# Idle-time matrix products, a reordered first chunk and sums kept in PSUM, in a fused delta-rule attention and two-layer feed-forward kernel

## The chip, the cores and the metric

The kernel runs on one core of one Trainium2 chip. Its engines each work through their own list of instructions and wait for each other by semaphores: PE (TensorE, matrix products), DVE (VectorE), ACT (ScalarE), POOL (GpSimd) and SP (SyncE, which here only starts DMA transfers). The metric is the device time of one execution in microseconds (us); the time before is the median of three runs.

## The reference

Three stages follow one another. A delta-rule attention walks over 768 positions for 4 x 8 heads; two feed-forward blocks follow on 3072 tokens, the first with a softplus, the second with h*cos(h).

```python
k_n = k / (np.linalg.norm(k, axis=-1, keepdims=True) + 1e-06)
for t in range(S):                                   # S = 768, head_dim 48
    y[:, :, t] = einsum('bhd,bhde->bhe', q[:, :, t], state)
    v_old = einsum('bhde,bhd->bhe', state, kt)
    state = state + bt * einsum('bhd,bhe->bhde', kt, vt - v_old)
...
h = x @ w_in                                         # 384 -> 2048
g = np.maximum(h, 0.0) + np.log1p(np.exp(-np.abs(h)))
x = g @ w_out                                        # 2048 -> 384
...
h = x @ w_in2
return (h * np.cos(h)) @ w_out2
```

## The kernel before, in words

The positions are cut into six chunks of 128 (two halves of 64, "step 0" and "step 1" of a chunk). Inside a half, the recurrence becomes a triangular system. For each chunk the 32 x 32 diagonal blocks are inverted by a substitution of 31 rounds, two instructions a round: for chunk 0 DVE does it (`first_solve`), for every later chunk POOL does it (`substitute`, lines L563 and L566), and all use the one buffer `inv`, so that POOL can begin chunk 1 only when DVE has read chunk 0's inverse out of it (`turn_inverse`, L1161, then POOL's memset L546).

A chunk then goes through jobs whose names stand in the code: M1 (`merge_inner`, L1474) and F1 (`merge_outer`, L1489) put the off-diagonal block together; `fill_diagonal` and `fill_first_diagonal` (ACT) place the inverse; V0 and V1 (`solve_values`, L1523) solve for the values; KS1 carries the first half over to the second; SN0 and SN1 update the state; Y0, Y1 read out; YT0, YT1 turn the result into x, split in a high and a low part (x_hi on ACT, x_lo on DVE, L1072 and L1079).

Every fp32 product of the feed-forward is three fp32r products of high and low parts, so weights and activations are split too. ACT writes the high part of a weight piece (`high_weights`), and DVE (`low_weights`, L1124, pieces 0 to 3 of the first layer) or POOL (`low_quarters`, pieces 4 to 7) the low part.

Chunk 0 has PE to itself (`begin`, `first`). From then on the 16 feed-forward steps of tile t (`product1` L1843 to L1845, then `product2` L1865 and L1872) are interleaved with the jobs of chunk t+1: each engine has a generator (`attention_1`, `attention`) whose pieces are taken in a fixed order, two to a step. The order is written out by hand in the tables `FIRST`, `ORDER_1` and `ORDER`; the tables also decide in which PSUM bank a job's result lies.

In a softplus step n, ACT writes log(1+exp(-|h|)) to `tmp` (L938 to L942), DVE adds max(h,0) into `tmp` (L1355), casts that to `g_hi` (L1362) and subtracts for `g_lo` (L1364). `product1(n+2)` may overwrite the PSUM bank of h when `h_used` says that L1355 is done. Some steps' banks are lent to a job between two uses (`LENDER`, `LOAN`: in tile 0 those of steps 2 and 9 to 13).

Of the kernel before, what the change touches and what calls it, by code (L numbers as in the profile page):

```python
# [8 lines left out]
ALU = mybir.AluOpType  # L9
# [24 lines left out]
RUNS = P // RUN  # L34
STORES = 8 * RUNS
HEADSTART = 2
STAGE1 = (0, 1, 3, 0, 3, 0, 3, 0)
STAGE2 = (0, 1, 2, 3, 0, 1, 2, 3)

# [10 lines left out]

FRONT = ("T0", "T1", "S0", "S1")
AHEAD = ("KS0",)
FIRST = ("Q0", "P0", "K1", "T1", "Q1", "P1", "X1", "T0", ("M1", 0), ("M1", 1), ("F1", 0), "V0", ("F1", 1), "KS1",
         "V1", "YT0")
ORDER_1 = ("Q0", "KS0", "P0", "T1", "S1", "T0", "M1", "F1", "V0", "SN0", "S0", "KS1", "Y0", "V1", "Q1", "SN1", "P1",
           "YT0", "Y1", "YT1", "KS0")
# [78 lines left out]
def build(nc, ctx, q, k, v, beta, pieces1, pieces2, x2, out):  # L135
# [5 lines left out]
    def sem(name):  # L141
        return ctx.enter_context(nc.semaphore(name))
# [77 lines left out]
    def ps(name, n):  # L220
# [19 lines left out]
    blocks_filled, scores_masked, blocks_moved, upper_set = (  # L240
        sem("blocks_filled"), sem("scores_masked"), sem("blocks_moved"), sem("upper_set"))
    beta_ready, beta_taken = sem("beta_ready"), sem("beta_taken")
    filled, from_state = sem("filled"), sem("from_state")
    taken = [sem(f"taken{i}") for i in range(4)] + [sem("lent_taken")]
    squared, norm_read, log_set, rooted, norm_step, kn_set = (
# [3 lines left out]
    invN_step, invN_set, invT_set, diag_set = sem("invN_step"), sem("invN_set"), sem("invT_set"), sem("diag_set")  # L249
    xh_set = sem("xh_set")  # L250
    w_hi_set, wp_hi_set, w_split = sem("w_hi_set"), sem("wp_hi_set"), sem("w_split")
    h_ready, h_used = sem("h_ready"), sem("h_used")
    act_step, dve_step = sem("act_step"), sem("dve_step")
    log_ready, rounded, turn_ready = sem("log_ready"), sem("rounded"), sem("turn_ready")
    g_hi_set, g_ready, g_used = sem("g_hi_set"), sem("g_ready"), sem("g_used")
# [4 lines left out]
    def cid(c, job, i=0):  # L260
        return CONTENT[c, job, i]
# [51 lines left out]

    def await_room(eng, n):
        if n in LENDER:
            eng.wait_ge(h_used, LENDER[n] + 1)
        elif TURN[n]:
            eng.wait_ge(taken[slot(n)], TURN[n])

# [12 lines left out]
    def ring(n):  # L332
        return n % 2 if n < FUSED else n % RING

    def before(n):

        if n < 2:
            return None
        if n < FUSED:
            return n - 2  # L340
        return n - 2 if n < FUSED + 2 else n - 4 if n >= FUSED + 4 else None

    def gring(n):
        return n % 2 if n < FUSED else n % RING
# [288 lines left out]
    def _(act):  # L633
# [149 lines left out]
        def first():  # L783
            take_transposes(0, "Q0", qT)
            take_scores("P0", pT)
            take_scores("K1", key_cross)
            take_transposes(1, "T1", knT[:, fill_of(1, 1)])
            take_transposes(0, "Q1", qT)
            for h in range(2):
                move_blocks(1, 1, h)  # L790
            take_upper(1, 1)
            take_scores("P1", late_pT)
            take_scores("X1", query_cross)
            take_transposes(1, "T0", knT[:, fill_of(1, 0)])
            for h in range(2):
                move_blocks(1, 0, h)
            for n in range(2):
                high_weights(n)
            fill_first_diagonal(0, 1)
            fill_first_diagonal(0, 0)  # L800
            take_outer(0, 0)
            fill_first_diagonal(1, 1)
            fill_first_diagonal(1, 0)
            take_outer(0, 1)
            square(2)
            act.wait_ge(filled, cid(0, "V0", 1) + 1)
            act.wait_ge(blk_set, blocks_until(1))
            take_upper(1, 0)
            high_weights(2)
            act.wait_ge(diag_set, 8)  # L810
            take_first_y(0)
            take_first_y(1)
            take_x(0, 0, "YT0")
            take_late_x()
# [182 lines left out]
    def _(dve):  # L997
# [101 lines left out]
        def scale_keys(c):  # L1099
            dve.wait_ge(norm_step, c * 6 + 6)  # L1100
            g = 2 * c % 4
            for s in ((0,), (1,)) if c == 0 else ((0, 1),):
                keys = kn[:, g + s[0]:g + s[-1] + 1, :, 0:D]
                source = k_2[:, :, :, :] if c == 2 else keys
                if c == 2:
                    dve.wait_ge(filled, cid(0, "SN1", 1) + 1)
                by = norm[:, 2, s[0] * U:s[-1] * U + U].rearrange("p (s u) -> p s u", u=U)
                nc.vector.tensor_tensor(keys, source, by.unsqueeze(3).to_broadcast([P, len(s), U, D]), ALU.mult).then_inc(kn_set, 1)

        def reduce_step(s):  # L1110
# [79 lines left out]
        def first():  # L1190
            turn_solved(0)
            scale_inverse(0)
            turn_inverse(0)
            take_diagonal(1)
            take_inner(0, 0)
            take_inner(0, 1)
            dve.wait_ge(consts_set, 3)
            take_delta(0, 0, "V0")
            mask_scores("P0", pT)
            take_rest(0, 1, "KS1")  # L1200
            mask_scores("P1", late_pT)
            take_delta(0, 1, "V1")
            low_weights(0)
            low_weights(1)
            take_x(0, 0, "YT0")
            take_late_x()
            low_weights(2)

        def attention_1():
# [140 lines left out]
        def main(n):  # L1350
            h, g = bank[4 + ring(n)][:, :], tmp[ring(n)][:, :]
            hi, lo = g_hi[gring(n)][:, :], g_lo[gring(n)][:, :]
            if n < LAST // 2:
                dve.wait_ge(log_ready, n + 1)
                nc.vector.scalar_tensor_tensor(out=g, in0=h, scalar=0.0, in1=g, op0=ALU.max, op1=ALU.add).then_inc(h_used, 1)  # L1355
            else:
                dve.wait_ge(act_step, n * 2 + 2)
                nc.vector.tensor_tensor(g, h, g, ALU.mult).then_inc(h_used, 1)
            if before(n) is not None:
                dve.wait_ge(g_used, before(n) + 1)  # L1360
            dve.wait_ge(h_used, n + 1)
            nc.vector.tensor_copy(hi, g).then_inc(g_hi_set, 1)  # L1362
            dve.wait_ge(g_hi_set, n + 1)
            nc.vector.tensor_tensor(lo, g, hi.bitcast(FP32), ALU.subtract).then_inc(g_ready, 1)  # L1364
# [37 lines left out]
    def _(pe):  # L1402
# [244 lines left out]
        def begin():  # L1647
# [10 lines left out]
            for s in range(2):  # L1658
                early_gram(0, s)

        def first():
            pe.wait_ge(q_loaded, 32)
            transposes(0, "Q0", qn)
            scores(0, 0)
            cross("K1", other_keys)
            keys_transposed(1, 1)
            pe.wait_ge(q_loaded, 64)
            transposes(0, "Q1", qn)
            early_gram(1, 1)
            scores(0, 1)  # L1670
            cross("X1", other_queries)
            keys_transposed(1, 0)
            early_gram(1, 0)
            pe.wait_ge(blanked, 3)
            merge_inner(0, (0,))
            merge_inner(0, (1,))
            merge_outer(0, (0,))
            solve_values(0, 0, "V0")
            merge_outer(0, (1,))
            await_pair(pe, cid(0, "V0"))  # L1680
            on_deltas(room_for("KS1"), key_cross, delta_0, filled)
            pe.wait_ge(scores_masked, 1)
            pe.wait_ge(blk_set, blocks_until(1))
            pe.wait_ge(upper_set, grams(1, 1))
            on_deltas([first_out(0, o) for o in range(2)], pT, delta_0, out_filled)
            solve_values(0, 1, "V1")
            pe.wait_ge(upper_set, grams(1, 0))
            on_deltas([first_out(1, o) for o in range(2)], query_cross, delta_0, out_filled, final=False)
            await_pair(pe, cid(0, "V1"))
            pe.wait_ge(scores_masked, 2)  # L1690
            on_deltas([first_out(1, o) for o in range(2)], late_pT, delta, out_filled, first=False)
            turn_out(0, "YT0", "Y0")
            turn_late()
# [128 lines left out]
        def product1(n):  # L1822
            t, ft = divmod(n, FT)
            if t in (0, TILES):
                await_weights(t // TILES, True, ft)
            if ft == 0:
                if t < TILES:
                    if t == 0:
                        pe.wait_ge(out_taken, 6)
                    else:  # L1830
                        await_pair(pe, cid(t, "YT1"))
                else:
                    pe.wait_ge(x_lo_set, t - TILES + 1)
            if before(n) is not None:
                pe.wait_ge(h_used, before(n) + 1)
            if n == 1:
                await_taken(pe, max(m for m in range(BASE) if slot(m) == 0))
            if n - 2 in LOAN:
                await_taken(pe, LOAN[n - 2])
            hi, lo = x_hi[t % 2], x_lo[t % 2]  # L1840
            dst = bank[4 + ring(n)][:, :]
            for kt in range(KT):
                mm(dst, wi_hi[:, ft, kt, :], hi[:, kt, :], start=(kt == 0), stop=False)  # L1843
                mm(dst, wi_hi[:, ft, kt, :], lo[:, kt, :], start=False, stop=False)  # L1844
                last = mm(dst, wi_lo[:, ft, kt, :], hi[:, kt, :], start=False, stop=(kt == KT - 1))  # L1845
            last.then_inc(h_ready, 1)
# [80 lines left out]
```

## Time and profile before

| what | value |
|---|---|
| median of three runs | 996.38 us (995.96 to 997.78) |
| the profiled execution: time, span | 996.12 us, 994.0 us |
| PE busy | 950.6 us (96%) |
| DVE, ACT, POOL busy | 734.9, 517.9, 332.6 us |
| granted clock of PE in the first five of 40 slices | 0.9, 0.7, 0.6, 0.9, 0.9 and more |

The span is what the trace covers; about 2 us of the execution's time lie around it. PE is busy in nearly all of it, so that time can come from little but the stretches where PE waits. The page's 40 slices show PE under nine tenths only in the first four, which are 99 us.

### The profile page before, as it was taken

Reading aid. Unit: us, or ns where it says so; the run is one execution under the profiler, and the core shown is the slowest. Engines: PE = TensorE matmul, PEld = TensorE weight load, DVE = VectorE, ACT = ScalarE, POOL = GpSimd, SP = SyncE. Lnnn points to the kernel's source line nnn. Section 1 sums busy time; section 2 is a strip of 40 time slices with the busy share of each in tenths; the row PEclk is TensorE's granted clock in tenths of the full one; section 3 lists DMA queues with packets and bytes.
Section 4 is the critical chain, followed back from the end, with each engine's and each line's share of the span. In section 5 each row is a group of like instructions: output and inputs, shape, how many; then the busy total and the mean of one; then the engine's idle time right before and its main releaser. Section 6 shows DMA issues by size and latency. Waiting matters only on the chain.

```text
span 994.0 us, 23444 instructions
## 1 busy us (share of the span) xinstructions
PE 950.6 (96%) x9960; PEld 791.2 (80%) x9960; DVE 734.9 (74%) x1132; ACT 517.9 (52%) x854; POOL 332.6 (33%) x417
## 2 busy tenths in 40 slices
PE   4479989999999999999999999999999999999998
PEld 3468778888888888788788888888888888888897
DVE  5978786778687777856746668868778777688775
ACT  5665644563655456444545546545555455554543
POOL 2089748804940791296002793100101001001000
PEclk9769999999999999999999999999999999999999
DMA  9314113102200310111006311001102001010011
GB/s 211 66 34 98 33 50 66 49 15 46 66 9 19 66 49 2 26 27 48 18 3 222 95 32 64 1 1 25 40 1 65 1 12 53 0 32 2 1 33 32
DMA packets 110679, 42.50 MB, mean 43 GB/s; under 512 B 89040, under 2 KB 105936, under 8 KB 110576
## 3 DMA queue, kind: packets, MB, share of 16 engines
q1 hardware_dynamic: 105984, 39.73, 16.0%
q10 hardware_dynamic: 4592, 1.28, 0.7%
q8 instruction: 79, 1.29, 0.5%
q14 instruction: 24, 0.20, 0.1%
HBM read 31.56 MB, written 9.44 MB: 41 GB/s over the span
## 4 chain that ended last, share of the span: by engine, by line
PE 81%; DVE 10%; POOL 5%; issue 2%; ACT 1%; DMA 0%; SPq 0%; DVEq 0%; POOLq 0%
PE quad L1865 15%; PE bank L1843 8%; PE bank L1844 8%; PE bank L1845 8%; PE quad L1872 8%; PE bank L1865 7%; PE quad L1843 4%; PE quad L1844 4%; PE quad L1845 4%; PE bank L1872 3%; POOL inv L566 3%; DVE blk L1037 2%; POOL blk L563 2%; PE bank L1411 1%; PE quad L1863 1%
## 5 line engine op out<-in xcount | busy, mean ns | idle before, releaser
L1364 DVE TENSOR_TENSOR g_lo<-tmp,g_hi 128x512 fp32r<-128x512 f32 x192 | 155.7, 811 | 6.6
L1843 PE MATMUL bank<-x_hi,wi_hi 128*128 128x512 f32 x372 | 146.5, 394 | 1.6 <-issue 1.6
L1845 PE MATMUL bank<-x_hi,wi_lo 128*128 128x512 f32 x372 | 145.0, 390 | 0.0
L1844 PE MATMUL bank<-x_lo,wi_hi 128*128 128x512 f32 x372 | 145.0, 390 | 0.0
L1865 PE MATMUL quad<-g_hi,wo_hi 128*128 128x512 f32 x368 | 143.6, 390 | 0.0
L1865 PE MATMUL quad<-g_hi,wo_lo 128*128 128x512 f32 x368 | 143.4, 390 | 0.0
L566 POOL TENSOR_TENSOR inv<-inv,blk 128x31 f32<-128x31 f32 (+15 forms) x155 | 121.2, 782 | 12.2
L1872 PE MATMUL quad<-g_lo,wo_hi 128*128 128x512 f32 x368 | 117.3, 389 | 0.0
L603 POOL TENSOR_TENSOR x_lo<-x_raw,x_hi 128x1536 fp32r<-128x1536 f32 x6 | 23.2, 3859 | 269.2 <-ACT x_hi L635 269.2
L1362 DVE CAST g_hi<-tmp 128x512 fp32r<-128x512 f32 x192 | 98.0, 510 | 20.2 <-PE quad L1872 0.5
L929 ACT ACTIVATE tmp<-bank,consts 128x512 f32<-128x512 f32 x72 | 49.7, 690 | 119.0 <-PE bank L1845 119.0
L1345 DVE TENSOR_SCALAR tmp<-tmp 128x512 f32<-128x512 f32 x96 | 54.5, 568 | 73.2 <-ACT tmp L929 73.2
L563 POOL TENSOR_TENSOR blk<-blk,inv 128x31 f32<-128x31 f32 (+15 forms) x155 | 94.2, 608 | 12.5
L1843 PE MATMUL quad<-x_hi,wi_hi 128*128 128x512 f32 x204 | 81.6, 400 | 2.2 <-DVE x_lo L1079 2.2
L1844 PEld LDWEIGHTS bank<-x_lo,wi_hi 128*128 128x128 f32 x372 | 69.9, 188 | 15.4 <-issue 1.8
L1845 PEld LDWEIGHTS bank<-x_hi,wi_lo 128*128 128x128 f32 x372 | 69.8, 188 | 14.6
L1843 PEld LDWEIGHTS bank<-x_hi,wi_hi 128*128 128x128 f32 x372 | 69.9, 188 | 14.0
L1865 PEld LDWEIGHTS quad<-g_hi,wo_hi 128*128 128x128 f32 x368 | 69.1, 188 | 14.9
L1865 PEld LDWEIGHTS quad<-g_hi,wo_lo 128*128 128x128 f32 x368 | 69.1, 188 | 14.8
L1872 PEld LDWEIGHTS quad<-g_lo,wo_hi 128*128 128x128 f32 x368 | 69.1, 188 | 14.5
L1845 PE MATMUL quad<-x_hi,wi_lo 128*128 128x512 f32 x204 | 79.6, 390 | 0.0
L1844 PE MATMUL quad<-x_lo,wi_hi 128*128 128x512 f32 x204 | 79.5, 390 | 0.0
(220 smaller groups left out, 1933.1 us busy)
## 6 DMA issues: line engine op xcount, KB each, us to landing
stage<-in_moe_w_in SPq DMA_DIRECT2D x32, 192.0 KB, 3.1
stage<-in_moe_w_out SPq DMA_DIRECT2D x8, 768.0 KB, 5.1
qn<-in_q SPq DMA_DIRECT2D x24, 192.0 KB, 3.7
x_t<-x_res SPq DMA_DIRECT2D x6, 768.0 KB, 3.4
x_raw<-x_t SPq DMA_DIRECT2D x6, 768.0 KB, 4.9
res_v<-in_v SPq DMA_DIRECT2D x22, 192.0 KB, 3.7
out_x<-res SPq DMA_DIRECT2D x160, 24.0 KB, 1.5
kn<-in_k SPq DMA_DIRECT2D x32, 96.0 KB, 3.1
```

Source lines behind the costliest of these rows:

```text
L563: nc.gpsimd.tensor_tensor(prod, blk[:, j + 1:BLK, j:j + 1].to_broadcast(shape), inv[:, j:j + 1, 0:j + 1].to_broadcast(shape), ALU.mult).th ...
L566: nc.gpsimd.tensor_tensor(inv[:, j + 1:BLK, 0:j + 1], inv[:, j + 1:BLK, 0:j + 1], prod, ALU.subtract).then_inc(inv_ready if j == BLK - 2 e ...
L603: nc.gpsimd.tensor_tensor(flat(x_lo[t % 2][:, :, :]), x_raw[t % 2][:, :], flat(x_hi[t % 2][:, :, :]).bitcast(FP32), ALU.subtract).then_inc ...
L929: nc.scalar.activation(tmp[ring(n)][:, :], bank[4 + ring(n)][:, :], ACT.Identity, bias=consts[:, 0:1], scale=INV_2PI).then_inc(rounded, 1)
L1345: nc.vector.tensor_scalar(t, t, MAGIC, None, ALU.subtract).then_inc(dve_step, 1)
L1362: nc.vector.tensor_copy(hi, g).then_inc(g_hi_set, 1)
L1364: nc.vector.tensor_tensor(lo, g, hi.bitcast(FP32), ALU.subtract).then_inc(g_ready, 1)
L1843: mm(dst, wi_hi[:, ft, kt, :], hi[:, kt, :], start=(kt == 0), stop=False)
L1844: mm(dst, wi_hi[:, ft, kt, :], lo[:, kt, :], start=False, stop=False)
L1845: last = mm(dst, wi_lo[:, ft, kt, :], hi[:, kt, :], start=False, stop=(kt == KT - 1))
L1865: mm(acc[b][:, :], w[:, ft, cols], hi[:, :], start=first and w is wo_hi, stop=False)
L1872: last = mm(acc[b][:, :], wo_hi[:, ft, cols], lo[:, :], start=False, stop=final)
```

## The change

PE's part: `keep_busy` issues products of the identity with itself, whose result nobody reads, into the bank that the next job will take: 16 ahead of M1's first half, 8 ahead of F1's first half, 2 ahead of F1's second half, 3 ahead of KS1. F1's second half moves ahead of V0 (in `FIRST` too, so that banks and turns follow).

ACT's part: the squares of chunk 2's keys and the high part of weight piece 2 move up ahead of chunk 0's diagonal fills; both copies of F1's results stand together, with one pair of fills left behind them.

DVE's part: the mask of P0 moves ahead of V0's delta; the low part of weight piece 1 moves behind the four x_lo.

PSUM part: in the first seven feed-forward steps, but for step 2 whose bank is lent, DVE writes the sum back into h's own bank, and casts and subtracts from there; the bank is then free when `g_ready` is set, not at `h_used`. Ahead of scaling chunk 2's keys, DVE copies the 32 factors of each row to a PSUM bank and multiplies from there.

```diff
+BESIDE = 7
-... ("M1", 0), ("M1", 1), ("F1", 0), "V0", ("F1", 1), "KS1",
+... ("M1", 0), ("M1", 1), ("F1", 0), ("F1", 1), "V0", "KS1",
...
+    def summed_in_place(n):
+
+        return n < BESIDE and n not in LOAN
...
+            square(2)
+            high_weights(2)
             fill_first_diagonal(0, 1)
             fill_first_diagonal(0, 0)
+            fill_first_diagonal(1, 1)
             take_outer(0, 0)
-            fill_first_diagonal(1, 1)
+            take_outer(0, 1)
             fill_first_diagonal(1, 0)
-            take_outer(0, 1)
-            square(2)
...
             take_upper(1, 0)
-            high_weights(2)
...
+                if c == 2:
+                    dve.wait_ge(g_ready, 4)
+                    nc.vector.tensor_copy(bank[4 + ring(3)][:, 0:2 * U], by).then_inc(factors_laid, 1)
+                    dve.wait_ge(factors_laid, 1)
+                    by = bank[4 + ring(3)][:, 0:2 * U]
...
+            mask_scores("P0", pT)
             take_delta(0, 0, "V0")
-            mask_scores("P0", pT)
...
             low_weights(0)
-            low_weights(1)
             take_x(0, 0, "YT0")
             take_late_x()
+            low_weights(1)
             low_weights(2)
...
-                nc.vector.scalar_tensor_tensor(out=g, in0=h, scalar=0.0, in1=g, op0=ALU.max, op1=ALU.add).then_inc(h_used, 1)
+                stays = summed_in_place(n)
+                nc.vector.scalar_tensor_tensor(out=h if stays else g, in0=h, scalar=0.0, in1=g, op0=ALU.max,
+                                               op1=ALU.add).then_inc(h_summed if stays else h_used, 1)
+                g = h if stays else g
...
+        def keep_busy(n, count):
+
+            await_room(pe, n)
+            for _ in range(count):
+                mm(place(n)[:, 0:P], ident[:, :], ident[:, :], start=True, stop=True)
...
             pe.wait_ge(blanked, 3)
+            keep_busy(cid(0, "M1", 0), 16)
             merge_inner(0, (0,))
             merge_inner(0, (1,))
+            keep_busy(cid(0, "F1", 0), 8)
             merge_outer(0, (0,))
+            keep_busy(cid(0, "F1", 1), 2)
+            merge_outer(0, (1,))
             solve_values(0, 0, "V0")
-            merge_outer(0, (1,))
+            keep_busy(cid(0, "KS1"), 3)
...
             if before(n) is not None:
-                pe.wait_ge(h_used, before(n) + 1)
+                if summed_in_place(before(n)):
+                    pe.wait_ge(g_ready, before(n) + 1)
+                else:
+                    pe.wait_ge(h_used, left_by(before(n)))
```

On PE, in chunk 0 from the last Gram products on, the order before is this (M1 at L1474, F1's halves at L1489, V0 and V1 at L1523, KS1 the first L1615):

```order
L1454 MATMUL quad<-knT 64x64 x32
L1474 MATMUL bank<-aT,blk 64x64 x32
L1489 MATMUL bank<-aT,m_0 64x64 x16
L1523 MATMUL bank<-res_v,aT 64x48 x32
L1489 MATMUL bank<-aT,m_0 64x64 x16
L1615 MATMUL bank<-delta,key_cross 64x48 x32
```

The same place in the changed kernel, whose lines have other numbers (L1687 is `keep_busy`):

```order
L1476 MATMUL quad<-knT 64x64 x32
L1687 MATMUL bank<-ident 128x128 x16
L1496 MATMUL bank<-aT,blk 64x64 x32
L1687 MATMUL bank<-ident 128x128 x8
L1511 MATMUL bank<-aT,m_0 64x64 x16
L1687 MATMUL bank<-ident 128x128 x2
L1511 MATMUL bank<-aT,m_0 64x64 x16
L1545 MATMUL bank<-res_v,aT 64x48 x32
L1687 MATMUL bank<-ident 128x128 x3
L1637 MATMUL bank<-delta,key_cross 64x48 x32
```

The 16 products stand ahead of M1's wait for the inverse, so they run right behind the Gram products; F1's second half now stands ahead of V0.

On DVE, from M1's transposes to the first feed-forward step, before:

```order
L1170 STREAM_TRANSPOSE m_0<-bank 32x8x32 x8
L1054 TENSOR_TENSOR delta<-bank,beta_key 128x8x48 x2
L1187 TENSOR_TENSOR pT<-pT,mask 128x1024
L1046 TENSOR_TENSOR res<-res,bank 128x8x48 x2
L1187 TENSOR_TENSOR late_pT<-late_pT,mask 128x1024
L1054 TENSOR_TENSOR delta<-bank,beta_key 128x8x48 x2
L1124 TENSOR_TENSOR wi_lo<-stage,wi_hi 128x1536
L1124 TENSOR_TENSOR wo_lo<-stage,wo_hi 128x1536
L1072 TENSOR_TENSOR x_lo<-bank,x_hi 128x3x128 x2
L1079 TENSOR_TENSOR x_lo<-quad,x_hi 128x3x128 x2
L1124 TENSOR_TENSOR wi_lo<-stage,wi_hi 128x1536
```

And in the changed kernel:

```order
L1186 STREAM_TRANSPOSE m_0<-bank 32x8x32 x8
L1203 TENSOR_TENSOR pT<-pT,mask 128x1024
L1064 TENSOR_TENSOR delta<-bank,beta_key 128x8x48 x2
L1056 TENSOR_TENSOR res<-res,bank 128x8x48 x2
L1203 TENSOR_TENSOR late_pT<-late_pT,mask 128x1024
L1064 TENSOR_TENSOR delta<-bank,beta_key 128x8x48 x2
L1140 TENSOR_TENSOR wi_lo<-stage,wi_hi 128x1536
L1082 TENSOR_TENSOR x_lo<-bank,x_hi 128x3x128 x2
L1089 TENSOR_TENSOR x_lo<-quad,x_hi 128x3x128 x2
L1140 TENSOR_TENSOR wo_lo<-stage,wo_hi 128x1536
L1140 TENSOR_TENSOR wi_lo<-stage,wi_hi 128x1536
```

The first mask moves ahead of the delta, and the second weight piece behind the x_lo.

Step 3 and chunk 2's keys on DVE, in the changed kernel (before, all of these wrote to and read from `tmp` and `norm`, and there was no copy):

```order
L1372 SCALAR_TENSOR_TENSOR bank<-bank,tmp 128x512
L1384 CAST g_hi<-bank 128x512
L1386 TENSOR_TENSOR g_lo<-bank,g_hi 128x512
L1120 COPY bank<-norm 128x32
L1124 TENSOR_TENSOR kn<-k,bank 128x32x48
```

One of the two inputs of each large instruction now lies in PSUM, and one small copy is new.

## Rows read from the trace of the kernel before

**Rows 1.** Waits of PE, 74 to 160 us: engine line <- releaser: total us, times, longest.

```profile
PE quad L1843 <- DVE x_lo L1079: 2.2, 1, 2.2
PE bank L1843 <- issue: 1.6, 1, 1.6
PE bank L1865 <- DVE g_hi L1362: 0.9, 1, 0.9
...
PE bank L1474 <- DVE blk L1157: 0.3, 1, 0.3
```

**Rows 2.** Chain that ended last, 0 to 140 us: start us, us, what.

```profile
51.99 0.96 POOL inv L546
...
108.80 2.26 DVE blk L1153
111.09 1.70 DVE blk L1157
```

**Rows 3.** Timeline of PE: start us, us, instruction group [idle before <-releaser].

```profile
13.22 3.65 PE L1411 MATMUL bank<-ident,kn 128*128 128x128 f32 x16 [7.47 <-DVE kn L1108]
...
34.33 1.13 PE L1438 MATMUL bank<-qT,knT 48*64 48x64 f32 x64
...
50.17 3.32 PE L1474 MATMUL bank<-aT,blk 32*64 32x64 f32 x64 [8.47 <-issue]
55.07 1.97 PE L1489 MATMUL bank<-aT,m 32*64 32x64 f32 x32 [1.58 <-DVE m L1170]
...
62.49 1.96 PE L1615 MATMUL bank<-delta,key_cross 64*64 64x48 f32 x64
```

**Rows 4.** Windows: length, busy us of PE, PEld, DVE, ACT, POOL; granted clock.

```profile
43.50:50.10 6.60, 0.00 (x0) 0.00 (x0) 6.15 (x15) 2.26 (x2) 0.00 (x0) 0.50 0.00 0
50.10:67.00 16.90, 13.58 (x360) 13.09 (x364) 11.29 (x17) 10.79 (x21) 13.39 (x21) 0.50 0.01 3
```

**Rows 5.** Timeline of DVE, 50 to 75 us.

```profile
53.09 3.69 DVE L1170 STREAM_TRANSPOSE m<-bank 32x256 f32<-32x256 f32 x8
60.76 1.02 DVE L1054 TENSOR_TENSOR delta<-bank,beta_key 128x384 f32<-128x384 f32 x2 [3.98 <-PE bank L1523]
61.70 1.51 DVE L1187 TENSOR_TENSOR pT<-pT,mask 128x1024 f32<-128x1024 f32 x1
...
67.59 1.02 DVE L1054 TENSOR_TENSOR delta<-bank,beta_key 128x384 f32<-128x384 f32 x2 [0.73 <-PE bank L1523]
...
70.74 1.98 DVE L1124 TENSOR_TENSOR wo_lo<-stage,wo_hi 128x1536 fp32r<-128x1536 f32 x1
...
73.57 1.00 DVE L1079 TENSOR_TENSOR x_lo<-quad,x_hi 128x384 fp32r<-128x384 f32 x2
```

**Rows 6.** Timeline of ACT, 50 to 75 us.

```profile
72.25 0.90 ACT L635 ACTIVATE x_hi<-quad 128x384 fp32r<-128x384 f32 x2
```

**Rows 7.** Timeline of POOL: rounds of chunk 1, then of chunk 5 (from 455 us).

```profile
74.16 0.80 POOL L566 TENSOR_TENSOR inv<-inv,blk 128x240 f32<-128x240 f32 x1
...
97.24 2.11 POOL L566 TENSOR_TENSOR inv<-inv,blk 128x207 f32<-128x207 f32 x1
...
106.09 0.68 POOL L563 TENSOR_TENSOR blk<-blk,inv 128x87 f32<-128x87 f32 x1
...
455.50 0.76 POOL L566 TENSOR_TENSOR inv<-inv,blk 128x207 f32<-128x207 f32 x1
...
463.28 0.35 POOL L563 TENSOR_TENSOR blk<-blk,inv 128x87 f32<-128x87 f32 x1
```

**Rows 8.** DVE, groups of 55.7 to 108.8 us: busy us, mean ns.

```profile
L1364 DVE TENSOR_TENSOR g_lo<-tmp,g_hi 128x512 fp32r<-128x512 f32 x6 | 6.1, 1023 | 0.2
...
L1362 DVE CAST g_hi<-tmp 128x512 fp32r<-128x512 f32 x6 | 3.2, 526 | 0.5
L1108 DVE TENSOR_TENSOR kn<-k,norm 128x1536 f32<-128x1536 f32 x1 | 2.1, 2106 | 0.0
L1355 DVE SCALAR_TENSOR_TENSOR tmp<-quad,tmp 128x512 f32<-128x512 f32 x3 | 2.0, 683 | 2.6 <-ACT tmp L942 2.6
```

More of the change, by code:

```diff
@@ L52 @@
 AHEAD = ("KS0",)
-FIRST = ("Q0", "P0", "K1", "T1", "Q1", "P1", "X1", "T0", ("M1", 0), ("M1", 1), ("F1", 0), "V0", ("F1", 1), "KS1",
+FIRST = ("Q0", "P0", "K1", "T1", "Q1", "P1", "X1", "T0", ("M1", 0), ("M1", 1), ("F1", 0), ("F1", 1), "V0", "KS1",
          "V1", "YT0")
@@ L242, in build @@
     beta_ready, beta_taken = sem("beta_ready"), sem("beta_taken")
+    factors_laid = sem("factors_laid")
     filled, from_state = sem("filled"), sem("from_state")
@@ L251, in build @@
     w_hi_set, wp_hi_set, w_split = sem("w_hi_set"), sem("wp_hi_set"), sem("w_split")
-    h_ready, h_used = sem("h_ready"), sem("h_used")
+    h_ready, h_used, h_summed = sem("h_ready"), sem("h_used"), sem("h_summed")
     act_step, dve_step = sem("act_step"), sem("dve_step")
@@ L315, in await_room @@
         if n in LENDER:
-            eng.wait_ge(h_used, LENDER[n] + 1)
+            eng.wait_ge(h_used, left_by(LENDER[n]))
         elif TURN[n]:
@@ L341, in before, with left_by @@
         return n - 2 if n < FUSED + 2 else n - 4 if n >= FUSED + 4 else None
+    def summed_in_place(n):
+        return n < BESIDE and n not in LOAN
+    def left_by(n):
+        return n + 1 - sum(summed_in_place(i) for i in range(n + 1))
     def gring(n):
@@ L1106, in scale_keys @@
                     dve.wait_ge(filled, cid(0, "SN1", 1) + 1)
-                by = norm[:, 2, s[0] * U:s[-1] * U + U].rearrange("p (s u) -> p s u", u=U)
+                by = norm[:, 2, s[0] * U:s[-1] * U + U]
+                if c == 2:
[3 more added lines that the diff above has]
+                    by = bank[4 + ring(3)][:, 0:2 * U]
+                by = by.rearrange("p (s u) -> p s u", u=U)
                 nc.vector.tensor_tensor(keys, source, by.unsqueeze(3).to_broadcast([P, len(s), U, D]), ALU.mult).then_inc(kn_set, 1)
@@ L1360, in main @@
                 dve.wait_ge(g_used, before(n) + 1)
-            dve.wait_ge(h_used, n + 1)
+            if summed_in_place(n):
+                dve.wait_ge(h_summed, n + 1 - left_by(n))
+            else:
+                dve.wait_ge(h_used, left_by(n))
             nc.vector.tensor_copy(hi, g).then_inc(g_hi_set, 1)
@@ L1834, in product1 @@
             if before(n) is not None:
-                pe.wait_ge(h_used, before(n) + 1)
+                if summed_in_place(before(n)):
+                    pe.wait_ge(g_ready, before(n) + 1)
+                else:
+                    pe.wait_ge(h_used, left_by(before(n)))
             if n == 1:
```

## The prediction

> **What bounds the kernel now.** PE is busy in 950.6 of 994.0 us, so I looked first for the stretches in which it is not: the 40 slices put them into the first 99 us, and the list of PE's waits from 74 us on names what little is left [rows 1]: 2.2 us for x_lo ahead of the first feed-forward product, 0.3 at chunk 1's M1, 0.9 for a g_hi some 12 us later, and 1.6 "for nothing that the profile shows" ahead of a product at 137 us. After 145 us PE hardly waits, so whatever is won before then stays won to the end.
>
> The chain that ended last shows who sets the pace up to there [rows 2]: not PE but POOL's substitution of chunk 1. It begins at 51.99, when DVE has read chunk 0's inverse; it ends at 108.8; DVE then transposes it (2.26) and scales it (1.70), and at 112.8 M1 starts, for which PE has waited just 0.3 us. So two paths arrive together at chunk 1's M1: PE's own work (at 112.5), and POOL's chain (at 112.8). Shortening either alone gives next to nothing; the reader should keep both in mind.
>
> PE's path begins with chunk 0. There the granted clock falls while PE waits for the substitution (0.50 from 43.5 on) and stays at 1.2 GHz to 67 us [rows 4]; a block of 64 matmul records takes 1.96 us there and 1.13 at 2.4 GHz [rows 3].
>
> **POOL's chain, the change's PSUM part.** I compared each of the 62 instructions of POOL's chain in chunk 1 with the same shape in chunks 2 to 5. Chunk 1 pays extra wherever DVE runs a large instruction whose tensor inputs both lie in SBUF. Beside the scaling of chunk 2's keys (96.65, 2.11 us [rows 8]) the POOL instruction takes 2.11 against 0.76 in chunk 5 [rows 7]: 1.35. Beside g_lo of step 5 it takes 0.68 against 0.35: 0.33 [rows 7]; steps 0, 1, 3 and 4 cost 0.35, 0.55, 0.34 and 0.31 in the same way, 1.88 in all five. Beside DVE's x_lo, which has the form that the new g_lo gets (one input in PSUM, one in SBUF), POOL's instruction takes 0.80, no more than elsewhere [rows 5, 7]. So I take it that the whole excess goes: 1.35 + 1.88 = 3.2 us. Bounds: nothing if a PSUM input should block as much (the 0.80 speaks against it), and 3.7 if the small delays beside the casts go too. Step 2 keeps its delay, and so do the four weight pieces. The mask that moves to 56.8 costs POOL about what it cost at 61.7; the substitution's start is not moved by anything.
>
> What it costs DVE: g_lo in the old form takes 1.02 on average, because it is held up as well; in the new form half a microsecond for 384 columns (the two x_lo from 73.57 take 1.00), by columns about 0.7 [rows 5, 8]. The cast, 0.53 on average and 0.43 at best, has no row from PSUM; between 0.43 and the 0.7 of a two-input instruction I take 0.65. A step's three thus need no more than before. The factor copy is one small instruction (0.2 to 0.4, like the 32-column ones of that stretch), and the multiply falls from 2.11 to some 1.7 without POOL in its way; nothing lost. The bank's later release costs nothing: `product2(n)` stands ahead of `product1(n+2)` on PE and waits for the same `g_ready(n)` already.
>
> The Trainium skill ("VectorE: DVE Perf Modes", "Why PSUM operands drop a tier") says that a PSUM operand takes the two-results-a-cycle mode from an fp32 cast, which speaks against the change. The trace has no cast from PSUM; by that rule the cast loses some 0.2 us, and it would be seen only where PE is waiting for g_hi.
>
> **From M1 on.** With M1 ready at 112.8 - 3.2 = 109.6, DVE's step 6 follows: its g_lo took 1.39 beside POOL's weight work and now about 0.7, less 0.2 for the cast and some for the sum, so that the next transpose (invT) starts some 0.35 earlier again. ACT's fills and step 8's softplus hang on that transpose, and step 8's g_hi is what PE waited 0.9 for [rows 1]. POOL's path there gains 3.2 + 0.35 = 3.55.
>
> **PE's path, chunk 0.** The prices are these. One unread product is two records of 128 columns; a record took 3.65/16 = 0.23 at the low clock [rows 3], so a product costs 0.46 there and about half, 0.23 to 0.27, at the high one. The 16 run from 41.7 and end near 46, inside a wait of 8.5 us: free. The 8 follow M1 (50.17 to 53.49); F1's first half can start at 54.94, when half of the eight transposes are done [rows 5]. At the high clock they end by 54.1, free; at the low clock by 57.15, 2.1 late. The 2 and the 3 cost up to 0.5 and 0.8, where PE otherwise waits for ACT and DVE.
>
> Gains: F1's first half, V0 and KS1 are blocks of about 1.96 at the low and 1.13 at the high clock, 0.83 each, 2.5 in all. KS1 also stood behind F1's second half by 0.6 (62.49 against the delta's end at 61.78 [rows 3, 5]). The mask's 1.51 goes into DVE's idle 3.98 ahead of V0's delta [rows 5]. ACT's moved pair of fills lies ahead of F1's result, for which ACT otherwise waits, and its squares and weight piece in its idle time before 50 us (2.26 us busy of 6.60 [rows 4]): free. Low clock until the eight products are through: 2.5 + 0.6 - 2.1 = 1.0. High clock from M1 on: 3.1, and 0.5 more since F1 and M1 are shorter.
>
> After V1's delta (ends 68.61 [rows 5]) DVE had two weight pieces and four x_lo to 74.57; one piece of 1.98 now goes behind. PE's and ACT's own path there ends with x_hi at 73.15 [rows 6] and the last x_lo 0.5 behind it, so of the 1.98 about 1.3 is won. The piece that moved falls into DVE's idle 2.6 us ahead of step 0's sum, where DVE waits for ACT [rows 8]: covered, with 0.6 to spare; were it not, product2 of step 0 would wait.
>
> So the first product comes 2.3 to 4.9 us earlier; call it d. PE's path can give d plus the waits it has before 125 us, 0.3 + 0.9 [rows 1]: d + 1.2, at least 3.5.
>
> **The sum.** The smaller of 3.55 and d + 1.2 (3.5 to 6.1): 3.5 us. The profiled execution (996.12, span 994.0) would come to 992.6; against the median 996.38, 0.26 above it, I forecast 992.9. If d is large, PE waits for POOL at M1: the new bound.
>
> **The rivals.** (a) The unread products don't help: the clock falls in what is left of the wait (46 to 50.2), and the 8 run at the low clock and so do the blocks behind them until KS1. The Trainium skill ("TensorE: Matmul & The Clock Gate", "HAM oscillation") has an idle gap of PE take the clock back to half; the trace agrees with a fall at 43.5 after work that ended at 41.7 [rows 4]. Against it: 6.9 us of unbroken work then follow, where before M1 stood between gaps. F1 -2.1, the two halves and V0 in a row -1.3, KS1 +0.6, then 1.3 and 2.0 from the blocks that come after the rise and the moved piece: d about 0.6, gain 1.8: 994.6.
>
> (b) A PSUM input blocks POOL too, or POOL is held by something else: M1 stays at 112.8, only the 0.35 is left: 996.0.
>
> (c) The 1.6 us ahead of the product at 137 us, for which I know no semaphore, is PE's instructions arriving late, beside a large transfer. 29 more products move where the code falls; it may go (991.3) or another such wait may come (994.5).
>
> (d) Slower: the clock stays at 1.2 GHz through all of chunk 0, as it did from 43.5 to 67 but longer. F1's first half ends at 59.2, V0 at 64.1, KS1 at 67.4, the three blocks after it take 1.96 each instead of 1.1, the transposes 1.5 each: the first product near 79.5, d = -4.8, gain -3.6: 1000.0. It decides for slower once the first product comes after 77.9. The trace speaks against it: the clock rose at 67 after 8.3 us with PE at work from 58.7 on.
>
> **How the numbers follow.** As forecast (992.9) 0.55; (c) shorter 0.12, (c) longer 0.08; (a) 0.10; (b) 0.10; (d) 0.05. Two microseconds, 0.2%, are about what a measurement of this kernel can tell from no change; faster means under 994.4. Forecast, (c) shorter and half of (c) longer and a little of (a) lie there: 0.74. Same: the rest of (a), (b), (c): 0.2. Slower 0.06. The range runs from (c) shorter with the upper bound of POOL's excess, 990.8, to (b), 996.0.
>
> **What would show it.** Right: POOL's instruction beside chunk 2's keys at about 0.9, those beside g_lo at their chunk 5 times, the chain's end near 105.6; granted clock 1.00 in most of 57 to 67; first product at 70 to 72.4; M1 near 109.6 with PE waiting 0.5 to 3 us ahead of it. Wrong: POOL still at 2 us beside the keys (b); F1's first half at 1.9 us and later than 57 (a, d); a new wait of PE without a releaser after 75 us (c).

## The result and the profile after

The changed kernel takes 991.18 us, the median of six runs (990.56 to 994.6); the kernel before took 996.38 in six runs beside them (995.68 to 997.78). The ratio is 0.995, with a 95% interval of 0.9939 to 0.9961: 5.2 us faster, where 3.5 were forecast. The profiled execution took 991.74 (span 989.5), 4.4 less than the one of before.

Waits of PE in the changed kernel, 74 to 160 us (beside [rows 1]):

```profile
PE bank L1526 <- issue: 0.4, 1, 0.4
PE bank L1900 <- DVE g_hi L1384: 0.3, 1, 0.3
```

M1's wait for the inverse and the 1.6 without a releaser are gone, and the wait for g_hi has shrunk from 0.9 to 0.3. Timeline of PE in chunk 0 (L1687 is `keep_busy`; beside [rows 3]), and M1 of chunk 1:

```profile
41.67 3.84 PE L1687 MATMUL bank<-ident 128*128 128x128 f32 x32
50.03 3.17 PE L1496 MATMUL bank<-aT,blk 32*64 32x64 f32 x64 [4.52 <-DVE blk L1173]
53.13 3.78 PE L1687 MATMUL bank<-ident 128*128 128x128 f32 x16
56.84 1.23 PE L1511 MATMUL bank<-aT,m 32*64 32x64 f32 x32
...
62.05 1.15 PE L1637 MATMUL bank<-delta,key_cross 64*64 64x48 f32 x64 [0.28 <-issue]
...
65.36 1.03 PE L1637 MATMUL quad<-delta,query_cross 64*64 64x48 f32 x54
68.08 0.37 PE L1637 MATMUL quad<-delta,query_cross 64*64 64x48 f32 x10 [1.70 <-issue]
...
72.80 0.47 PE L1878 MATMUL quad<-x_hi,wi_hi 128*128 128x512 f32 x1 [1.58 <-DVE x_lo L1089]
...
110.28 1.16 PE L1496 MATMUL bank<-aT,blk 32*64 32x64 f32 x64
```

The 16 products run in 3.84 us, the 8 in 3.78: 0.24 and 0.47 each, the two prices of the prediction. F1's first half starts at 56.84, which is late (55.07 before), but it and the blocks behind it take 1.15 to 1.23 instead of 1.97. At 68.08 there is a new wait of 1.70 that nothing visible ends. The windows say what the clock did (the column behind the bracket of POOL; beside [rows 4]):

```profile
41.70:50.10 8.40, 3.88 (x37) 3.69 (x36) 7.82 (x19) 6.76 (x8) 0.00 (x0) 1.00 0.01 2
50.20:57.00 6.80, 6.80 (x82) 6.46 (x82) 6.63 (x12) 3.76 (x6) 4.61 (x7) 0.50 0.01 2
57.00:72.80 15.80, 11.81 (x471) 10.61 (x471) 9.08 (x14) 9.03 (x22) 14.24 (x20) 1.00 0.22 61
```

The fall that stood at 43.5 now stands at 50.2, behind the 4.5 us wait, and the clock is back at 57 instead of 67. POOL's chain in chunk 1 (beside [rows 7]), at chunk 2's key scaling, at the instruction that g_lo of step 5 held up before, at the one beside that g_lo now, and at its end:

```profile
95.90 0.76 POOL L576 TENSOR_TENSOR inv<-inv,blk 128x207 f32<-128x207 f32 x1
...
102.95 0.36 POOL L573 TENSOR_TENSOR blk<-blk,inv 128x87 f32<-128x87 f32 x1
...
103.90 0.31 POOL L573 TENSOR_TENSOR blk<-blk,inv 128x60 f32<-128x60 f32 x1
...
105.04 0.27 POOL L576 TENSOR_TENSOR inv<-inv,blk 128x31 f32<-128x31 f32 x1
```

2.11 has become 0.76 and 0.68 has become 0.36, the times of chunk 5. Step 5's g_lo now starts at 103.83, beside the row at 103.90, and that row's 0.31 is what the same shape took before with no g_lo beside it (107.36). The chain ends at 105.31, against 108.77; it also began 0.12 earlier (51.87 against 51.99), so 3.34 of the 3.46 are its own. DVE (beside [rows 5, 8]):

```profile
70.70 1.02 DVE L1082 TENSOR_TENSOR x_lo<-bank,x_hi 128x384 fp32r<-128x384 f32 x2 [2.42 <-ACT x_hi L645]
...
77.24 0.70 DVE L1372 SCALAR_TENSOR_TENSOR quad<-quad,tmp 128x512 f32<-128x512 f32 x1 [0.59 <-ACT tmp L952]
...
93.07 0.69 DVE L1384 CAST g_hi<-bank 128x512 fp32r<-128x512 f32 x1
93.80 0.69 DVE L1386 TENSOR_TENSOR g_lo<-bank,g_hi 128x512 fp32r<-128x512 f32 x1
94.62 0.19 DVE L1120 COPY bank<-norm 128x32 f32<-128x32 f32 x1
94.85 1.75 DVE L1124 TENSOR_TENSOR kn<-k,bank 128x1536 f32<-128x1536 f32 x1
```

g_lo takes 0.69, the cast 0.69, the copy 0.19, the multiply 1.75. The moved weight piece left DVE 0.59 idle ahead of step 0's sum, as priced. Where the time came from, at marks of the two timelines:

| mark | before | after | earlier by |
|---|---|---|---|
| first feed-forward product starts | 74.72 | 72.80 | 1.92 |
| POOL's chain ends | 108.77 | 105.31 | 3.46 |
| M1 of chunk 1 starts | 112.84 | 110.28 | 2.56 |
| product2 of step 8 starts (the wait for g_hi) | 125.09 | 121.18 | 3.91 |
| the V job that follows in chunk 1 (behind the wait at 137) | 147.05 | 141.70 | 5.35 |
| end of the span | 994.0 | 989.5 | 4.5 |

Marks of two executions compare only to within some 0.7 us: M1 of chunk 0, which starts when DVE has chunk 0's inverse scaled, comes between 49.58 and 50.29 in the twelve traces of this document, and no edit touches that substitution. A distance between two marks of one trace is the better number.

### The profile page after: what moved, and what is told of

It reads as the page before. It is cut to its first block, busy times and chain, and to the rows that moved or that the text cites. A ratio compares the mean times of both kernels' runs of the same rounds, so it can differ in the third digit from the quotient of the medians.

```text
span 989.5 us, 23560 instructions
## 1 busy us (share of the span) xinstructions
PE 953.4 (96%) x10018; PEld 794.6 (80%) x10018; DVE 732.7 (74%) x1133; ACT 517.6 (52%) x854; POOL 328.1 (33%) x417
## 4 chain that ended last, share of the span: by engine, by line
PE 81%; DVE 11%; POOL 5%; issue 2%; ACT 1%; DMA 0%; SPq 0%; DVEq 0%; POOLq 0%
PE quad L1900 15%; PE bank L1878 8%; PE bank L1879 8%; PE bank L1880 8%; PE quad L1907 8%; PE bank L1900 7%; PE quad L1878 4%; PE quad L1880 4%; PE quad L1879 4%; PE bank L1907 3%; POOL inv L576 3%; DVE blk L1047 2%; POOL blk L573 2%; PE quad L1898 1%; PE bank L1433 1%
## 5 line engine op out<-in xcount | busy, mean ns | idle before, releaser
L1386 DVE TENSOR_TENSOR g_lo<-tmp,g_hi 128x512 fp32r<-128x512 f32 x186 | 147.6, 794 | 6.4
L1384 DVE CAST g_hi<-tmp 128x512 fp32r<-128x512 f32 x186 | 95.8, 515 | 19.7 <-PE quad L1907 0.5
L573 POOL TENSOR_TENSOR blk<-blk,inv 128x31 f32<-128x31 f32 (+15 forms) x155 | 92.1, 594 | 12.5
```

The lines of the kernel that those rows point to most:

```text
L573: nc.gpsimd.tensor_tensor(prod, blk[:, j + 1:BLK, j:j + 1].to_broadcast(shape), inv[:, j:j + 1, 0:j + 1].to_broadcast(shape), ALU.mult).th ...
```

## The experiments

My theory is the one on record: POOL's chain and PE's path meet at M1 of chunk 1 and again at step 8, so each half of the change is worth little alone; POOL stands still beside a DVE instruction with both tensor inputs in SBUF. The rivals: one path alone bounds the kernel; the copy or a shifted moment, not PSUM, freed POOL; the moved pieces of DVE and ACT work made the gain. All kernels are timed against the kernel before on the same chip (996.82 us in the first session, 996.71 in the second, 996.28 in the third); "gain" is the distance of the medians.

**One half alone.** PSUM sums and factors with chunk 0 as before; the edit takes the products and all new orders out:

```diff
-            keep_busy(cid(0, "M1", 0), 16)
...
-            keep_busy(cid(0, "F1", 0), 8)
...
+            solve_values(0, 0, "V0")
             merge_outer(0, (1,))
-            solve_values(0, 0, "V0")
...
```

> The kernel before with only the PSUM part (sums of the first steps and chunk 2's key factors in PSUM; chunk 0 as before). Theory (two paths meet at chunk 1's M1, the later one counts): POOL's chain ends near 105.4 instead of 108.8, but PE still reaches M1 at 112.5; what falls away are PE's waits of 0.3 there and 0.9 at step 8, so 995.2, gain 1.2 us. Rival (POOL's chain alone sets the pace): M1 near 109.5, gain 3.5, 992.9. Second rival (a PSUM input changes nothing for POOL): chain ends at 108.8, 996.4.

994.41 us (993.43 to 995.88), ratio 0.9971 [0.996, 0.9982]: gain 2.4, where 1.2 was expected. POOL's chain ends at 104.63, but M1 starts at 111.21 and without a wait: PE's path sets it. It comes before the expected 112.5 because chunk 0 ran earlier in this execution, though nothing in it was changed (its M1 at 49.58, the first product at 73.65 against 74.72). And chunk 0 alone:

```diff
-BESIDE = 7
+BESIDE = 0
...
-                if c == 2:
...
-                    nc.vector.tensor_copy(bank[4 + ring(3)][:, 0:2 * U], by).then_inc(factors_laid, 1)
...
```

> The changed kernel without the PSUM part: unread products and the new order alone. Theory (two paths): first product near 72.8 as in the changed kernel, POOL's chain still ends near 108.7, M1 at 112.7 after PE has waited some 2 us for it: gain 0 to 0.4 from this, 996.0 to 996.4, less up to 1.6 if the wait without a releaser near 137 us goes because the code has moved (994.5). Rival (PE's path alone sets the pace): gain 2 to 3.5, with M1 near 110.

995.67 us (994.84 to 997.02), ratio 0.999 [0.9981, 0.9999]: gain 1.1. The first product starts at 73.23, 1.5 earlier, but POOL's chain ends at 108.86 and M1 starts at 112.92, both as before. PE waits only 0.33 for M1 and not the 2 us expected, since the granted clock fell to 0.50 from 73.9 to 77.3 and took PE's lead away. At step 8 nothing is left of it (125.53 against 125.09, behind a wait of 1.2 for g_hi). The wait at 137 us is gone, which the expectation had allowed for.

The halves give 2.4 and 1.1, the whole change 5.2: 1.7 belongs to neither alone, as two paths that meet twice would have it. The times alone do not settle this, since each of the three gains is known to about 1 us either way. The marks at step 8's product2 point the same way: 3.3 earlier with the PSUM half (0.6 of it the earlier chunk 0), 0.4 later with chunk 0 alone, 3.9 earlier with both. The prediction's "Shortening either alone gives next to nothing" holds for chunk 0 and not for the PSUM half, which gave more than the two waits of 0.3 and 0.9. From the first product to step 8's product2 the kernel before needs 50.37 us and this one 48.12; of these 2.25 the list of waits shows 1.19, and the rest are small losses of up to 0.3, ahead of the steps' products above all, which the list leaves out.

**Without the products**, everything else kept:

```diff
-            keep_busy(cid(0, "M1", 0), 16)
...
-            keep_busy(cid(0, "F1", 0), 8)
...
-            keep_busy(cid(0, "F1", 1), 2)
...
-            keep_busy(cid(0, "KS1"), 3)
```

> The changed kernel without the 29 unread products; order and PSUM part stay. Theory: the granted clock stays at 0.50 until about 67, but F1's first half starts at 55 instead of 56.8, so V1's delta ends near 67.7 instead of 66.6 and the first product comes near 73; the kernel is then within 1 us of the changed one, 991 to 992.2. Rival (the products carry the gain): first product after 74, 993.5 or more.

993.8 us (991.13 to 994.91), ratio 0.9959 [0.9944, 0.9974]: gain 3.0, with a wide spread. The first product comes at 73.34, near the 73 expected, but the median is the rival's (993.5 or more). The windows of its profiled execution:

```profile
43.50:50.10 6.60, 0.40 (x8) 0.43 (x10) 6.22 (x13) 4.76 (x4) 0.00 (x0) 0.50 0.00 0
50.10:64.20 14.10, 11.38 (x294) 10.92 (x294) 9.19 (x16) 9.52 (x20) 11.24 (x19) 0.50 0.01 2
64.20:71.20 7.00, 5.24 (x237) 4.64 (x232) 4.21 (x5) 2.14 (x6) 6.53 (x7) 0.98 0.14 30
71.20:78.00 6.80, 5.54 (x16) 4.19 (x15) 5.67 (x6) 1.64 (x4) 6.41 (x6) 0.50 0.59 149
```

The clock is low to 64.2, high for 7 us, and low again from 71.2 to 78, behind two waits of 1.3 each: M1 comes at 112.96 though POOL was ready at 104.80. So it is the second fall that costs, and not a late first product. The mean granted clock of the six executions fits this: 0.979 to 0.981 in the three at 994.6 to 994.9 us, 0.984 in the three at 991.1 to 993.0. The products buy the earlier rise; that they keep the second fall away is not shown, since it also comes in experiments that have them (last section).

**More products**, 32 ahead of M1 instead of 16, so that they fill the whole wait, and 24:

```diff
-            keep_busy(cid(0, "M1", 0), 16)
+            keep_busy(cid(0, "M1", 0), 32)
```

> The changed kernel with 32 instead of 16 unread products ahead of M1: at 0.24 us each they run from 41.7 to 49.4, still inside the wait for chunk 0's inverse. Expected: the clock does not fall at 50, F1's first half starts at 55.0 instead of 56.8 and the first product comes 1.5 to 2 us earlier. Theory (POOL's chain is now as late as PE): PE then waits for POOL at M1 (ready at 109.3) and the gain against the changed kernel is 0 to 0.5, 990.7 to 991.2. Rival (PE alone is the bound): 1.8 us faster than the changed kernel, 989.4.

991.77 us (990.4 to 992.03), ratio 0.9941 [0.9928, 0.9955]: no better than with 16, where 990.7 to 991.2 was expected. Two windows, and PE's largest waits from 74 us on:

```profile
50.10:67.00 16.90, 14.19 (x541) 13.17 (x539) 13.64 (x20) 10.64 (x23) 13.74 (x19) 1.00 0.02 4
...
110.70:114.00 3.30, 3.29 (x8) 2.61 (x9) 3.20 (x4) 0.66 (x1) 3.28 (x4) 0.50 0.65 171
```

```profile
PE bank L1496 <- DVE blk L1173: 1.4, 1, 1.4
PE bank L1900 <- DVE g_hi L1384: 0.2, 1, 0.2
```

Now the clock never falls in chunk 0 and the first product starts at 70.14, 2.7 earlier than with 16 (1.5 to 2 expected). It is all lost at M1: PE waits 1.4 for POOL's chain (end 105.26, as in the changed kernel), the clock falls behind that wait, and product2 of step 8 starts at 121.75. With 16 products PE comes to M1 about 1.0 after the scaled inverse is ready (109.3), with 32 it is there 1.4 before it: then POOL is the bound.

> The changed kernel with 24 instead of 16 unread products ahead of M1. Theory on the wait without a releaser in chunk 0 (PE's code arrives late at a fixed place in its list): with 16 products it came after the 54th of 64 records of the query_cross group, with 32 after the 22nd, without any after the 48th of the late_pT group, 58 records on; with 8 products more, of two records each, it must come after the 38th. Rival (a semaphore or a data wait): it stays at the start of a group or at the 54th. Time within 1 us of the changed kernel: 990.5 to 992; first product between 70.1 and 72.8.

991.06 us (990.29 to 991.39), ratio 0.9942 [0.993, 0.9954]: as with 16, and as expected. The first product comes at 71.96, 0.8 earlier than with 16, but M1 at 110.97, 0.7 later and without a wait: the clock was at 0.50 from 72.7 to 76.1, and PE lost its lead there. The place of its new wait is taken up below.

**The PSUM half in pieces.** Without the factor copy (the `if c == 2` block out):

> The changed kernel, but chunk 2's keys are scaled with the factors read from SBUF again. Theory (DVE's instruction with two SBUF inputs holds POOL up, and POOL's chain and PE meet at M1): POOL's instruction beside the scaling takes 2.1 us instead of 0.76, its chain ends 1.3 later than in the changed kernel (near 106.6), M1 comes 0.4 later, since PE only reaches it 1.0 after POOL there, and step 8's second product about 1 later: 992.2, 1.0 slower than the changed kernel. Rival (POOL alone sets the pace): M1 1.3 later, 992.5. Rival (the copy into PSUM does nothing): no change.

994.16 us (993.05 to 995.02), ratio 0.9973 [0.9962, 0.9984]: 3.0 above the changed kernel's median, 2.6 by the gains, where 1.0 was expected. POOL's instruction beside the scaling takes 1.98 (0.59 in the changed kernel), its chain ends at 107.02, M1 waits 0.26 for it (111.10), and product2 of step 8 waits 1.2 for its g_hi and comes 2.1 later than in the changed kernel, where 1 was expected. Is it PSUM, or the copy and the new moment? The copy kept, but into an idle slice of the same SBUF tile:

```diff
-                    nc.vector.tensor_copy(bank[4 + ring(3)][:, 0:2 * U], by).then_inc(factors_laid, 1)
+                    nc.vector.tensor_copy(norm[:, 1, 0:2 * U], by).then_inc(factors_laid, 1)
```

> The changed kernel with one thing different: the copy of chunk 2's key factors (128x32) goes to an idle slice of the same SBUF tile instead of to a PSUM bank, so the multiply that follows reads both inputs from SBUF. All instructions, waits and the order stay. Theory (POOL's update stands still because the multiply holds both inputs in SBUF): the POOL update beside the multiply is about 2.0 us instead of 0.76, the multiply about 2.4 instead of 1.75, the substitution ends near 107, as in the kernel without the copy (107.02), and the median is 993.5 to 994.7. Rival (the copy, or the moment at which the multiply comes, made the difference): the update stays at 0.76 and the median is within 0.5 us of the changed kernel's 991.2.

992.83 us (991.98 to 993.85), ratio 0.9965 [0.9953, 0.9976]: 1.7 above the changed kernel. POOL beside it, and the scaling on DVE:

```profile
94.92 2.19 POOL L573 TENSOR_TENSOR blk<-blk,inv 128x207 f32<-128x207 f32 x1
```

```profile
94.91 1.76 DVE L1124 TENSOR_TENSOR kn<-k,norm 128x1536 f32<-128x1536 f32 x1
```

POOL stands still for the multiply from SBUF and not for the one from PSUM: the copy and the moment are out. The expectation was wrong on two sizes. The multiply takes 1.76 here as well, so the 2.1 to 2.4 of the other kernels is not a price of SBUF inputs; and the chain ends at 106.57, not near 107, so the median is lower than the 993.5 to 994.7 expected. M1 waits 0.22 for the inverse. The sums in SBUF again, factors in PSUM:

```diff
-BESIDE = 7
+BESIDE = 0
```

> The changed kernel with the sums of the feed-forward steps in SBUF again; chunk 2's factors stay in PSUM, and so do the products and the order. Theory: each second-piece subtraction (g_lo) is again about 1.0 to 1.25 us instead of 0.69 and holds up a POOL update; POOL ends about 1.9 us later than in the changed kernel (107.2 against 105.3) and M1 of chunk 1 starts at 111.0 to 112.5; the median is 992.5 to 994.0. Rival (the factor multiply was the whole of POOL's excess): POOL ends by 105.9 and the median is within 0.5 us of 991.2.

993.33 us (992.92 to 994.49), ratio 0.9972 [0.9961, 0.9983]: 2.2 above the changed kernel, inside the expected band. The row beside step 5's g_lo and the end of the chain:

```profile
104.44 0.69 POOL L573 TENSOR_TENSOR blk<-blk,inv 128x87 f32<-128x87 f32 x1
...
106.85 0.27 POOL L576 TENSOR_TENSOR inv<-inv,blk 128x31 f32<-128x31 f32 x1
```

The 0.68 of [rows 7] is back, and the chain ends 1.8 later than in the changed kernel. From its start to its end it takes 55.50 instead of 53.44, 2.1 more, where the prediction's five g_lo were priced at 1.88.

**The orders in chunk 0.** The low part of weight piece 1 ahead of the x_lo again:

```diff
+            low_weights(1)
             take_x(0, 0, "YT0")
             take_late_x()
-            low_weights(1)
```

> The changed kernel, with the low part of weight piece 1 ahead of the x_lo again. In the changed kernel DVE waited 2.42 us for x_hi ahead of x_lo, more than the 1.98 that the piece takes. Theory: the piece fits into that wait and its move is worth nothing now, first product within 0.3 of 72.8, 991.2 to 991.5. Rival (the prediction's term): the first product comes 1.3 later, near 74.1, and the kernel is up to 1.3 slower, 992.5.

991.56 us (989.65 to 995.37), ratio 0.9953 [0.9937, 0.997]: no difference that can be told, and the first product comes at 72.67. DVE there:

```profile
68.26 2.13 DVE L1140 TENSOR_TENSOR wo_lo<-stage,wo_hi 128x1536 fp32r<-128x1536 f32 x1
70.58 1.02 DVE L1082 TENSOR_TENSOR x_lo<-bank,x_hi 128x384 fp32r<-128x384 f32 x2 [0.19 <-ACT x_hi L645]
```

The piece fits wholly into the 2.42 us for which the changed kernel's DVE waits for x_hi. With all old orders on PE, ACT and DVE, but products and PSUM kept (the edits of the first experiment without the products):

> The changed kernel with chunk 0's old order on PE, ACT and DVE; the unread products and the PSUM part stay. Theory: V0 then runs ahead of F1's second half, ACT's weight piece and squares come back behind V0, the mask behind V0's delta, the piece of 1.98 ahead of x_lo: first product 1 to 2.5 later than 72.8, M1 limited by PE: 992.2 to 993.7. Rival (the order is worth nothing, products and PSUM part carry it all): 991.2.

992.7 us (991.72 to 993.28), ratio 0.9958 [0.9946, 0.997]: 1.2 to 1.5 slower than with the new orders, as expected, but not for the reason expected. V0, again ahead of F1's second half, is preceded by a wait of 1.04. Yet the first product comes at 72.98, only 0.2 later (1 to 2.5 expected); the wait ahead of it that has no releaser is 0.75 instead of 1.70. M1 of chunk 1 starts at 112.24, without a wait and 39.26 behind the first product (37.48 in the changed kernel), as the clock fell again in between:

```profile
73.20:76.50 3.30, 3.30 (x9) 2.54 (x9) 1.55 (x1) 0.00 (x0) 3.13 (x3) 0.50 0.66 132
```

The new orders have seen such a fall too (24 products), so what the orders themselves are worth stays open.

## Why the prediction was right

**POOL's term** was 3.2 and measured 3.46 (3.34 without the earlier start), between 3.2 and the upper bound of 3.7. Both halves hold alone: the sums 1.8 of chain by its end and 2.1 by its length, the factors 1.3 to 1.7. Rival (b) is out by the row at 95.90. The cast lost 0.16 (0.69 against 0.53), 0.65 was taken. The Trainium skill ("VectorE: DVE Perf Modes", "Why PSUM operands drop a tier") expects such a loss; the trace agrees. Over a step's three instructions it cost nothing, since g_lo gave 0.33 back: it fell from 1.02 to 0.69, which it also takes from SBUF when POOL is idle (at 118.51 before).

**The order of the two paths.** The sum took the smaller of POOL's 3.55 and PE's d + 1.2. At M1 PE's was the smaller one: PE started it at 110.28 without a wait, though DVE had the scaled inverse ready at 109.3, so "PE waiting 0.5 to 3 us ahead of it" did not happen. At step 8 POOL's was the smaller one: PE waits 0.26 there for g_hi, and what leads to that g_hi is step 8's softplus, ACT's fills, and the transpose invT on DVE, before and after:

```profile
115.28 2.11 DVE L1161 STREAM_TRANSPOSE invT<-inv 128x1024 f32<-128x1024 f32 x1
```

```profile
111.36 2.12 DVE L1177 STREAM_TRANSPOSE invT<-inv 128x1024 f32<-128x1024 f32 x1
```

It comes 3.92 earlier: 3.46 from POOL and 0.46 from step 6, whose g_lo fell from 1.39 to 0.69 while its cast rose from 0.45 to 0.69 (0.35 was forecast). So the 3.55 of this path became 3.91 at step 8, for the reason given.

**d was mis-sized**: 1.92, where 2.3 to 4.9 stood. Three of its terms, by V1's delta first: it ends at 66.61 instead of 68.61 [rows 5], 2.0 earlier. The case that occurred is "Low clock until the eight products are through", and that alone was put at 1.0; it omitted that the blocks up to 67 us behind KS1 speed up as well. The moved weight piece was put at 1.3, though the prediction's own times leave it 0.9 (74.57 against 73.15 and 0.5); it was worth 0, because PE then ran into the new wait of 1.70: that held back the transposes and so x_hi, and DVE, free 2.4 us early, had nothing to do. Third, that wait stands in no term. Rival (c) had named the mechanism, but for chunk 1. A smaller slip: KS1's 0.6 is 0.7 by the two times given for it.

**The 1.2 was mis-sized the other way.** PE's path between the first product and step 8 could give 2.25 (50.37 against 48.12, the first experiment), because the small losses ahead of the steps' products were not in the sum. With d that makes 4.17 for PE, just above POOL's 3.91. That one error made up for the other is luck; with d as it was and 1.2 the sum would have given 3.1.

**Rival (c), shorter, occurred on top.** Between step 8 and the V job of chunk 1, PE needs 20.52 us instead of 21.96: the 1.59 wait at 137 us is gone, 0.4 at another place as before. This makes 5.35, of which about 0.9 is lost after 145 us, 0.6 of it to another new wait without releaser ahead of a V job. So the forecast's 3.5 was reached on POOL's path, and the excess of the gain over it comes mostly from (c). The reason that (c) gave, 29 more products, is not borne out: the wait is gone as well in the experiment without products.

**A reading ahead of the sum was off.** The slices of the page in which PE is under nine tenths are the first three and the sixth (its row begins 4479989), not the first four. The sixth, 124 to 149 us, holds the waits at step 8 and at 137 us; the list of waits had both, so no term changes.

**(a) and (d)** did not occur: the clock rose at 57. Of (a) this much is true: it fell at 50.2, after the 4.5 us that were left of the wait, and the 8 products ran at 1.2 GHz as priced. The Trainium skill ("TensorE: Matmul & The Clock Gate", "HAM oscillation") has an idle gap bring the clock down; the trace agrees in the two windows from 41.7 and 50.2 (1.00, then 0.50).

## What to carry to other kernels

Where two chains meet, price a change by the shorter gain at each meeting point, with the small gaps that a list of waits leaves out, and then build the halves apart: 2.4 and 1.1 alone made 5.2 together, each known to about 1 us. When another engine's instructions take three times their usual time, look at what runs beside them; moving one operand of DVE's instruction to PSUM gave POOL its time back for a copy of 0.19 us. And before filling a wait of PE with more work, look at which chain is next: 16 unread products won what 32 did.

## What was not expected of the hardware

**PE's instructions seem to come too late for a faster PE.** The wait of 1.70 stands at a fixed place of PE's list, counted in matmul records (the trace's entries for single matmul instructions). Timelines with 24 and with 32 products:

```profile
64.65 0.79 PE L1637 MATMUL quad<-delta,query_cross 64*64 64x48 f32 x38
67.04 0.61 PE L1637 MATMUL quad<-delta,query_cross 64*64 64x48 f32 x26 [1.59 <-issue]
```

```profile
64.99 0.84 PE L1637 MATMUL quad<-delta,query_cross 64*64 64x48 f32 x42 [1.00 <-issue]
```

Eight products are 16 matmul records, and the break moves from record 54 of the job, where it is in all seven kernels with 16 products, to 38 and to 22, 16 each time. Without products (before and two experiments) it stands behind record 48 of the next job, 58 later, as 29 products should move it. With the copy in SBUF a second such wait shows, 126 records ahead of the first:

```profile
63.88 0.33 PE L1637 MATMUL quad<-delta,pT 64*64 64x48 f32 x8 [1.35 <-issue]
...
67.62 0.37 PE L1637 MATMUL quad<-delta,query_cross 64*64 64x48 f32 x10 [1.43 <-issue]
```

The DMA view has a queue of kind "instruction". In the changed kernel, 60 to 66 us (40 slices of 0.15 us, then packets, MB, share):

```profile
GB/s 0 0 0 0 0 0 0 0 109 0 0 0 0 0 0 0 0 0 0 0 0 0 0 0 0 0 0 0 0 0 0 0 0 0 0 109 0 0 0 0
...
q8 instruction: 2, 0.03, 2.3%
```

One packet of about 16 KB at 61.2 and one at 65.3, nothing else. In all twelve kernels such a packet lies ahead of the wait, and the wait ends 2.3 to 3.0 us after it (65.3 and 68.08 here; 64.6 and 67.04 with 24 products; 62.5 and 64.99 with 32; 67.6 and 70.26 before). PE passes 126 records of these jobs in some 2 to 2.5 us at 2.4 GHz (64 in about 1.1), while packets come about 4 apart there; at 1.2 GHz it needs about 4 (64 in 1.96 [rows 3]). This fits a wait that grows where PE runs faster: 0.63 before, 1.70 after. That the packet carries just the instructions waited for is argued from these moments, not shown, and what sets its moment stays open. So does why the wait at 137 us vanished in the changed kernel: of the two experiments without products, the PSUM half alone still has 0.8 there, and the other none.

**The clock can fall again behind short waits.** In six of the ten experiments it went back to 0.50 for 3 to 7 us, behind one or two waits of 0.75 to 2.0 us: chunk 0 alone (73.9 to 77.3), no products (71.2 to 78), 32 products (110.7 to 114), 24 products (72.7 to 76.1), no factors (72.2 to 75.6) and the old order (73.1 to 76.5). In the changed kernel's profiled execution waits of 1.70 and 1.58, at 66.4 and 71.2, did not do it, nor did waits of that size in three experiments (the old place of the weight piece, the copy in SBUF, the sums in SBUF). This may be part of what spreads the times of one kernel by 3 us and more. Only profiled executions show a clock over time; the mean clock of each execution sorts the times without products, but not those of the kernel before (995.43 us at 0.981, 999.35 at 0.983), so the cause of the spread stays open.
